# Block means earlier and spread over the value tiles, fillers between the first attention pairs

### What does this kernel compute?

```python
k_sum = k.reshape(B, H, nb, block, D).max(axis=3)
v_sum = v.reshape(B, H, nb, block, D).mean(axis=3)
scores_l = scale * np.matmul(q, k.transpose(0, 1, 3, 2))
mask_l = np.abs(pos[:, None] - pos[None, :]) < window
scores_s = scale * np.einsum('bhsd,bhnd->bhsn', q, k_sum) + np.log(block)
a = softmax(concat([where(mask_l, scores_l, -1e9), scores_s]))
x = matmul(a, concat([v, v_sum]))          # B=2, H=8, S=768, D=64
h = x @ w_in;  g = h * np.cos(h);  x = g @ w_out     # 1536 x 512, d_ff 2048
h = x @ w_in2; g = h * np.tanh(softplus(h)); return g @ w_out2
```

### What does the change do?

Means of batch 0 are made in slots 2 and 3. POOL copies them into rows 96 to 119 of the value tiles of pairs 0 to 7, so that values are weighed by one product over 120 rows. Values of pairs 0 to 4 are weighed in other slots, fillers stand in slots 4 to 7, and the first products of steps 0 and 1 are cut into parts between the values of pairs 5 to 7. POOL's splits of w_out from chunk 2 on and VectorE's normalisation of pair 9 come later.

```diff
-    VALUES = [(), (), (), (), (), (0,), (1, 2), (3, 4), (5,), (6,), (7,)]
+    VALUES = [(), (), (), (), (), (), (0, 1), (2, 3), (4,), (5, 6), (7,)]
-    FILL = (0, 5, 1)
-    MEANS = {2: (0,), 3: (1, 2), 4: (3, 4), 5: (5,)}
+    FILL = (0, 5, 0, 0, 3, 3, 2, 1)
+    MEANS = {2: (0, 1, 2), 3: (3, 4, 5)}
...
+            def spread_vsum(p, behind):
+
+                pool.wait_ge(keys_ready, behind)
+                pool.wait_ge(vsum_sb, 1)
+                nc.gpsimd.tensor_scalar(v_early[WIN:KC, 2 * p:2 * p + 2].rearrange("r j i d -> r (j i) d"),
+                                        vsum[0][WIN:KC, p * P:(p + 1) * P].unsqueeze(1).broadcast_to([NS, 2 * NB, P]),
+                                        1.0, 0.0, ALU.mult, ALU.add).then_inc(vsum_spread, 1)
+                pool.wait_ge(vsum_spread, p + 1)
...
                 add_maxima(j)
+                if j in (5, 6, 7, 8):
+                    spread_vsum(j - 5, j + 1)
             split_in(0)
             split_in(1)
             split_out(0)
             split_in(2)
             split_out(1)
             split_in(3)
-            split_out(2)
-            split_out(3)
...
                 if EARLY_CHUNKS <= n + AHEAD < C:
                     split_in(n + AHEAD)
-                    split_out(n + AHEAD)
+                if EARLY_CHUNKS <= n + AHEAD < C + 2:
+                    split_out(n + AHEAD - 2)
...
                 if j < FIRST:
                     pe.wait_ge(v_in[j], 16)
-                    pe.wait_ge(vsum_sb, 1)
+                    pe.wait_ge(vsum_spread, j // 2 + 1)
                     if j >= 2:
                         pe.wait_ge(x_lo_done, j - 1)
-                    p, pt = PAIR[j][1], probs_t_tile(j)
-                    for h in range(2):
-                        nc.tensor.matmul(o_bank(j)[h * D:(h + 1) * D].rearrange("r u c -> r (u c)"),
-                                         vsum[0][WIN:KC, p * P + h * D:p * P + (h + 1) * D],
-                                         pt[WIN:KC, 2 * h * P:2 * (h + 1) * P], start=True, stop=False)
...
-                    return
-                pe.wait_ge(vw_in[j % 2], 32 * ((j - FIRST) // 2 + 1))
+                else:
+                    pe.wait_ge(vw_in[j % 2], 32 * ((j - FIRST) // 2 + 1))
...
-                    nc.tensor.matmul(ps[:, 3, 0:P], warm[:], warm[:], start=True, stop=True)
+                    nc.tensor.matmul(ps[:, 4, 0:P], warm[:], warm[:], start=True, stop=True)
...
             for i in range(FIRST + 1):
                 scores(i)
-                if i < len(FILL):
+                if i < 2:
                     keep_busy(FILL[i])
                 if i >= 2:
                     transpose_probs(i - 2)
                 for c in MEANS.get(i, ()):
                     sum_values(c)
                 for j in VALUES[i]:
+                    if i < len(FILL):
+                        keep_busy(FILL[i])
                     weigh_values(j)
+                if 2 <= i < len(FILL) and not VALUES[i]:
+                    keep_busy(FILL[i])
+            first_product(0, 0, 1)
+            weigh_values(5)
+            transpose_probs(7)
+            first_product(0, 1, 2)
             weigh_values(6)
-            transpose_probs(7)
-            first_product(0, 0, 2)
+            first_product(1, 0, 2)
+            weigh_values(7)
+            first_product(0, 2, 3)
+            first_product(1, 2, 3)
+            first_product(0, 3, 4)
             scores(FIRST + 1)
-            weigh_values(7)
-            first_product(0, 2, 4)
-            first_product(1)
+            first_product(1, 3, 4)
             sum_values_by_pair()
...
-                if i == 5:
+                if i == 3:
                     copy_vsum(0)
...
             normalise(FIRST - 1)
-            for j in VALUES[FIRST - 1]:
+            for j in range(2, 5):
                 x_lo_part(j)
...
-                if n == 0:
-                    normalise(FIRST)
-                    normalise(FIRST + 1)
+                if n < 2:
+                    normalise(FIRST + n)
```

More of the change, by code:

```diff
@@ L244, in attention_ffn @@
         vsum_sb = sem("vsum_sb")
+        vsum_spread = sem("vsum_spread")
         keys_ready = sem("keys_ready")
```

### Where does the old version spend its time?

One profiled execution on the slowest core, in us unless ns is written; L12 is line 12 of the kernel. 1 busy time (PEld: TensorE's weight loads), 2 busy tenths in 40 slices (PEclk: granted clock), 3 DMA queues, 4 the chain that ended last, 5 costly groups with the idle time before them and its releaser, 6 DMA issues.

```text
span 626.9 us, 8951 instructions
## 1 busy us (share of the span) xinstructions
PE 609.9 (97%) x3292; PEld 477.0 (76%) x3292; DVE 472.1 (75%) x840; ACT 319.4 (51%) x628; POOL 247.3 (39%) x230
## 2 busy tenths in 40 slices
PE   8899999999999999999999999999999999999996
PEld 6457777777777777888877777777888888888884
DVE  5438888886776666678888788888888887777775
ACT  5527665567655663334334644544554444544442
POOL 5552878872231122256776423242222222222221
PEclk9759999999999999999999999999999999999999
DMA  8997214111121100122323100000010000100001
GB/s 294 308 321 222 76 53 125 38 38 38 38 61 51 38 17 1 33 79 77 98 100 101 50 1 0 1 1 1 12 56 1 0 1 1 68 0 2 0 1 67
DMA packets 29035, 38.72 MB, mean 62 GB/s; under 512 B 10816, under 2 KB 15424, under 8 KB 28992
## 3 DMA queue, kind: packets, MB, share of 16 engines
q1 hardware_dynamic: 28992, 38.15, 19.5%
HBM read 34.21 MB, written 3.15 MB: 60 GB/s over the span
## 4 chain that ended last, share of the span: by engine, by line
PE 52%; issue 17%; DVE 16%; ACT 9%; POOL 5%; POOLq 0%; DVEq 0%; ACTq 0%
PE ps L692 20%; PE ps L649 8%; PE ps L651 7%; PE ps L650 7%; POOL g_lo L471 4%; DVE arg L950 3%; DVE arg L952 3%; PE ps L577 2%; ACT arg L848 2%; DVE g_raw L1014 2%; PE ps L595 2%; ACT probs L764 2%; DVE arg L946 1%; PE ps L626 1%; DVE turns L943 1%
## 5 line engine op out<-in xcount | busy, mean ns | idle before, releaser
L649 PE MATMUL ps<-x_hi,win_hi 128*128 128x512 f32 x384 | 154.3, 402 | 0.0
L651 PE MATMUL ps<-x_hi,win_lo 128*128 128x512 f32 x384 | 151.0, 393 | 0.0
L650 PE MATMUL ps<-x_lo,win_hi 128*128 128x512 f32 x384 | 150.5, 392 | 0.0
L471 POOL TENSOR_TENSOR g_lo<-g_raw,g_hi 128x512 fp32r<-128x512 f32 x47 | 61.3, 1303 | 196.0 <-ACT g_hi L802 183.9
L467 POOL TENSOR_TENSOR g_lo<-arg,g_hi 128x512 fp32r<-128x512 f32 x48 | 71.5, 1489 | 108.7 <-ACT g_hi L799 108.7
L848 ACT ACTIVATE arg<-arg,bias_halfpi 128x512 f32<-128x512 f32 x48 | 34.7, 724 | 120.8 <-DVE arg L952 120.7
L649 PEld LDWEIGHTS ps<-x_hi,win_hi 128*128 128x128 f32 x384 | 72.3, 188 | 18.6 <-issue 2.2
L651 PEld LDWEIGHTS ps<-x_hi,win_lo 128*128 128x128 f32 x384 | 72.3, 188 | 16.3
L650 PEld LDWEIGHTS ps<-x_lo,win_hi 128*128 128x128 f32 x384 | 72.4, 189 | 15.2
L692 PE MATMUL ps<-wout_hi,g_hi 128*128 128x512 f32 x188 | 74.9, 398 | 4.6 <-POOL g_lo L471 4.5
L692 PE MATMUL ps<-g_hi,wout_hi 128*128 128x512 f32 x192 | 77.6, 404 | 0.6
(11 more groups left out here) (93 smaller groups left out, 998.2 us busy)
## 6 DMA issues: line engine op xcount, KB each, us to landing
win_raw<-w_in_dram SPq DMA_DIRECT2D x32, 256.0 KB, 2.7
wout_raw<-w_out_dram SPq DMA_DIRECT2D x32, 256.0 KB, 3.4
k_t<-k_dram SPq DMA_DIRECT2D x8, 400.0 KB, 8.8
v_rows<-v_dram SPq DMA_DIRECT2D x4, 768.0 KB, 7.2
keys_ring<-kw_dram SPq DMA_DIRECT2D x16, 192.0 KB, 2.9
v_ring<-vw_dram SPq DMA_DIRECT2D x16, 192.0 KB
out_dram<-result SPq DMA_DIRECT2D x12, 256.0 KB, 2.2
q_ring<-q_dram SPq DMA_DIRECT2D x16, 128.0 KB, 2.6
```

The costliest lines, as they stand in the source:

```text
L471: nc.gpsimd.tensor_tensor(g2_lo[n % 3][:], g_raw[n % 2][:], g2_hi[n % 3][:].bitcast(F32), ALU.subtract).then_inc(g_lo_done, 1)
L649: nc.tensor.matmul(dst, win_hi[c][:, k, :], x_hi[t][k][:], start=(k == 0), stop=False)
L650: nc.tensor.matmul(dst, win_hi[c][:, k, :], x_lo[t][k][:], start=False, stop=False)
L651: last = nc.tensor.matmul(dst, win_lo[c][:, k, :], x_hi[t][k][:], start=False, stop=(k == KD - 1))
```

### How long did it take before?

| | |
|---|---|
| median of 3 runs | 624.46 us (624.25 to 628.67) |
| the profiled execution | 628.65 us, span 626.9 us |
| busy | TensorE 97%, VectorE 75%, ScalarE 51%, POOL 39% |
| granted TensorE clock, mean | 0.981 of full speed |
| one load of w_in or w_out (a chunk's) | 256 KB |
| keys, queries of one pair | 192 KB, 128 KB |
| means of batch 0 (L546) | 12 instructions, the last ends at 20.1 us |

### Faster or slower?

Change in run time: -0.72%.

| | before | changed |
|---|---|---|
| median | 628.61 us (624.25 to 629.61, 20 runs) | 623.78 us (622.83 to 624.74, 20 runs) |
| ratio, with 95% interval | | 0.9928 [0.9917, 0.9939] |
| profiled execution's span | 626.9 us | 622.4 us |
| mean granted clock of it | 0.981 | 0.989 |

The kernel became 0.72% faster by the ratio, about 4.5 us (the medians lie 4.8 us apart): within 1%, and just outside the predicted range of 614 to 623.5 us. The three runs known ahead of the prediction had a median of 624.46 us; over 20 runs it is 628.61 us.

What follows compares the result with a forecast made beforehand. The prediction took TensorE as the busy engine, held back by half clock and a load queue full until about 45 us. A 7 us cap less 2 us at half clock gave 5 us off 624.46: 619.5 us, range 614 to 623.5.

Steps and rivals of the forecast that it cites:

- the base of the subtraction: Whole kernel: the forecast gain of 5 us was taken off 624.46 us, the median of three runs, giving 619.5 us.
- a cap of 7 us less 2 us at half clock: Start of pair 10's scores: loads allow at most about 7 us of gain, remaining half clock takes 2, leaving 5 us.
- The half clock follows the wait for the means: TensorE before pair 0's values: its clock halves after a 1.67 us wait for copied means, which the change takes away.
- Mean products: 8 x 0.6 us at full clock: TensorE, values of pairs 0 to 7: the change takes out eight separate mean products, about 0.6 us each at full clock.
- Twelve fillers, about 3 us: TensorE, slots 4 to 7: the change adds twelve fillers of 0.26 us, about 3 us of work.
- The loads of pair 10 cap the gain near 49.5 us: Load queue: pair 10's keys and queries land near 49.5 us at the earliest, capping the gain at about 7 us.
- the 14 us that a held clock seemed to promise: TensorE: with full clock held, pair 10's scores would start near 42 us instead of 56.57, about 14 us earlier.
- Some stretch at half clock takes 2 us: TensorE: idling for pair 10's loads, or fillers too thin to hold the clock, leave some half clock, put at 2 us.
- POOL's spreading delays keys and splits, 627 us: POOL: spreading delays keys of pairs 6 and 7 and first weight splits; clock stays low longer, about 627 us.

### Why was the prediction nearly right in size and wrong in its number?

**The main cause.** The gain comes from taking the eight separate mean products (24 rows x 64 columns, four matmuls per pair) out of TensorE's work, and more by the clock than by their own time. With this alone done to the kernel before, it took 622.6 us (ratio 0.9892 [0.9869, 0.9914]). With these products put back into the changed kernel it took 629.5 us (1.0011 [0.9978, 1.0045]). With dense 128x128 matmuls of about the same duration in their place it took 624.8 us (0.9946 [0.9921, 0.997]). Half clock lasted 23.9 us before, and 20.5 us after its fall in the profiled execution with the products put back; the run with them alone taken out had full clock back after 6.8 us, and a second stretch of 6.8 us behind the wait for pair 10's load; the changed kernel had two stretches of 6.8 us. That the clock is the larger part shows within one kernel: with the products put back, the two executions at a mean clock of 0.995 took 624.7 and 624.9 us, the two at 0.981 about 633.

The profile of the kernel before shows what this looks like, in the windows (busy us of TensorE, of its weight loads, VectorE, ScalarE, POOL; then granted clock, DMA share, GB/s):

```profile
35.00:40.00 5.00, 5.00 (x44) 2.76 (x44) 1.65 (x9) 1.28 (x3) 4.12 (x5) 0.50 1.05 393
```

TensorE is busy for 5.00 us of 5.00, at half clock (1.2 GHz). The same window with the mean products alone taken out, 4.94 us busy at 0.99:

```profile
35.00:40.00 5.00, 4.94 (x77) 3.88 (x77) 1.75 (x10) 2.13 (x6) 3.94 (x5) 0.99 1.06 400
```

One rival stands: whenever the mean products were taken out or put back, the products with the values also went from 96 rows to 120 or back. No run had thin mean products beside values over 120 rows, so how much of the clock is due to either is not shown.

The Trainium skill, "TensorE: Matmul & The Clock Gate", Part 1, says that the clock is throttled by default and that TensorE's recent activity releases it. The run with the dense matmuls agrees (1.00 up to 50 us); the window of the kernel before shows that 5.00 us of busy time in a profile need not release it.

**The step that failed: the base of the subtraction.** I took 5 us off 624.46 us, the median of three runs. All rows came from an execution that took 628.65 us, and 20 runs have a median of 628.61. Of the 48 executions of the kernel before that are on record, three took 624.25 to 624.63 us and the other 45 took 626.74 to 630.83; two of the three rare ones were among the first three runs. The forecast gain of 5 us against a measured 4.5 (0.72% of 628.6) was close; taken off the time of the execution in the profile it would have given about 623.6 us. Measured: 623.78, against a range up to 623.5.

That the gain itself came out close is in part luck. The sum was a cap of 7 us less 2 us at half clock. In the trace pair 10's scores start 5.3 us earlier and not 7: where their load set the start, in three other runs, it came at 50.2 to 50.8 us and not at 49.5, and TensorE's waits for VectorE, which the sum left out, took the rest. The next first product then takes 2.0 us longer at half clock, as forecast, and about 1 us comes back in later steps, which the sum left out too.

**"The half clock follows the wait for the means": the step of the mechanism that failed.** The prediction expected a gain from taking this wait away. With six fillers in that wait the clock fell 5.9 us later, at the next waits, and the kernel took 628.6 us (0.9986 [0.9973, 1.0]). With the mean products out and that wait even longer (2.87 us in place of 1.67) the kernel had the whole gain. In the profiled execution of the changed kernel the fall still comes, at 29.5 us in place of 22.9; what is gained is that full clock is back after 6.8 us in place of 23.9.

**"Mean products: 8 x 0.6 us at full clock": too small a price.** In the profiled execution of the kernel before six of the eight ran at half clock, at 1.05 us each, and full clock was back only 4.6 us behind the last of these. In the median they cost 5.7 us in the changed kernel (629.5 against 623.8), the dense stand-in 1.0, with the first stretch at half clock gone as well. They do not always keep the clock down: in two of ten executions with them in the changed kernel its mean was 0.995.

**"Twelve fillers, about 3 us": no effect shown.** Without them the changed kernel took 623.4 us, 0.9911 [0.9896, 0.9926], against 0.9928 [0.9917, 0.9939] with them.

**The earlier means, the new slots and the cut first products: no gain shown.** The run with the mean products out and nothing else had none of these, nor the later splits and normalisation, and was not slower than the whole change.

**"The loads of pair 10 cap the gain near 49.5 us": confirmed, a little later.** In three kernels in which TensorE came earlier, the scores of pair 10 waited for their load and started at 50.23, 50.50 and 50.82 us; the one that started at 50.50 had waited 4.07 us. The changed kernel starts them at 51.28, without that wait. So of the 14 us that a held clock seemed to promise, about 6 were to be had. The prediction's own terms, a queue full until about 45 us and 3.5 us of loads behind it, add up to 48.5 and not to 49.5 us; the further microsecond has no source there, and the measured starts lie later still.

**"Some stretch at half clock takes 2 us": right in size.** What kept the changed kernel from the cap were two results of VectorE: TensorE waited 2.37 us for the low parts of pair 0 and 2.17 us for pair 8's normalisation, which stands behind step 0's argument reduction. Behind the second wait the clock fell again, and the next first product took 4.9 us in place of 2.9. With both results moved forward the kernel took 622.2 us (0.9896 [0.9874, 0.9917]), an interval that touches the changed kernel's.

**The other side, "POOL's spreading delays keys and splits, 627 us": did not come.** No wait of TensorE for keys from POOL or for split weights shows in the changed kernel up to 62 us.

### What carries over to other kernels?

Fold a product over a few rows into a neighbouring one where rows are free, even at the price of copies on an engine with time to spare: here its cost was not only its duration but also the clock at which everything around it ran. Read the granted clock beside the busy time, since 100% busy at half clock looks like a full engine. Before adding up a gain, look for the load that will be late when TensorE comes early; and subtract from the time of the execution that the rows come from.

### What did the runs show of the hardware that was not expected?

- TensorE stayed at half clock through 10 us and more of unbroken busy time, with thin products among the work: in the kernel before from 32.7 us, where its last wait ended, to 46.8. Whether it is the 24 rows, the 64 columns, the share of weight loads or the 96 rows of the products with the values that matters, no run here tells apart.
- A wait of 2.37 us was followed by half clock in the changed kernel, and one of 1.62 us at the same place with the thin mean products put back; a wait of 2.06 us there was not, with dense matmuls around it.
- The run-to-run spread goes with the mean clock. With the mean products put back, executions at 0.995 took 624.7 and 624.9 us, those at 0.981 about 633. The dense stand-in took 624.6 to 624.8 us at 0.994 and 0.995, about the same. The clock isn't all: the kernel before once took 629.19 us at 0.989, and the changed kernel 622.8 to 624.2 us at 0.995.
- VectorE's normalisation (128x480, two inputs) took 0.66 us in slots of the kernel before where POOL was idle, and 1.41 us beside POOL's weight splits in the changed kernel:

```profile
33.24 0.66 DVE L922 TENSOR_TENSOR probs<-probs,rtotal 128x480 f32<-128x480 f32 x1
```

```profile
27.67 1.41 DVE L929 TENSOR_TENSOR probs<-probs,rtotal 128x480 f32<-128x480 f32 x1
```

```profile
26.60 0.62 POOL L456 TENSOR_SCALAR win_hi<-win_raw 128x512 fp32r<-128x512 f32 x1
27.30 1.27 POOL L460 TENSOR_TENSOR win_lo<-win_raw,win_hi 128x512 fp32r<-128x512 f32 x1
28.53 1.03 POOL L456 TENSOR_SCALAR win_hi<-win_raw 128x512 fp32r<-128x512 f32 x1
```

The first row is VectorE's timeline of the kernel before, the second that of the changed kernel, and the last three are POOL's there. POOL's own copy took 1.03 us in place of 0.62. The Trainium skill, "GPSIMD Engine Reference", section 1, says that POOL and VectorE share their SBUF interfaces, with contention when a VectorE instruction has two SBUF inputs; these rows agree.
